# Filler products, and earlier value products, in the first two attention units

### What is the reference?

```python
# attention; the bias comes from a small network on the distance of two positions
scores = q @ k.transpose(0, 1, 3, 2) / sqrt(D)
x = (log1p(abs(i - j)) / log1p(max(i, 1)))[..., None]
scores = scores + (maximum(x @ w1 + b1, 0) @ w2)        # one bias per head
attn = softmax(scores)
out = attn @ v
# experts: e = argmax of the logits of a token
h = maximum(x[e] @ w1[e], 0);  y[e] = gate * (h @ w2[e])
# last layer
result = maximum(maximum(y @ w1, y @ w2), y @ w3) @ w_out
```

### What does the change do?

The code of the first head on TensorE becomes a function of its own. In the first unit, and once behind the first scores of the second, TensorE runs 19 more matmuls (128x128 by 128x512) of the unit's own queries and keys into a bank that is not read. In the second unit the first part of the value products follows the second scores and not the third, and the next two parts move up in the same way. The loop over the other heads keeps its order.

```diff
@@ -697,21 +697,37 @@
                     return turn_gate[:, it, columns]
                 return turn_gate[:, bass.ds(it, 1), columns].rearrange("p a c -> p (a c)")
 
-            def head(it, first):
+            def first_head():
+
+                for s in range(COMB):
+                    scores(0, 0, s + 1)
+                    if s == 0:
+                        pe.wait_ge(bias_sems["evacuated"], BIAS_STEPS - 1)
+                    unread(0, 3 if s < COMB - 1 else 5)
+                scores(0, 1, 0)
+                unread(0, 5)
+                pe.wait_ge(bias_sems["evacuated"], BIAS_STEPS)
+                pe.wait_ge(zeroed, 1)
+                for s in range(COMB):
+                    scores(0, 1, s + 1)
+                    if s + 1 < COMB:
+                        values(0, 0, VALUES[s + 1])
+
+            def unread(u, times):
+
+                for _ in range(times):
+                    nc.tensor.matmul(o_ps[:, QUADRANTS - 1, :], qT[u][0][:, 0:P], kT[u][0][:, 0:BANK], start=True, stop=True)
+
+            def head(it):
                 for u in range(2):
                     previous = (it, 0) if u else (it - 1, 1)
-                    if not (first and u == 0):
-                        scores(it, u, 0)
-                    if first and u == 1:
-                        pe.wait_ge(bias_sems["evacuated"], BIAS_STEPS)
-                        pe.wait_ge(zeroed, 1)
-                    if not first:
-                        values(it - 1, u, VALUES[COMB])
+                    scores(it, u, 0)
+                    values(it - 1, u, VALUES[COMB])
                     for s in range(COMB):
                         scores(it, u, s + 1)
-                        if s == 0 and not first:
+                        if s == 0:
                             outputs(it - 1, u)
-                        if s in VALUES and not (first and u == 0):
+                        else:
                             values(*previous, VALUES[s])
 
             def before_step(pe, s):
@@ -730,11 +746,11 @@
                     scores(0, 0, 0)
 
             bias_tensor(pe, before_step, after_step)
-            head(0, True)
+            first_head()
             pe.wait_ge(turn_gate_in, 16)
             pe.wait_ge(gate_placed, 1)
             with pe.Fori(1, HEADS) as it:
-                head(it, False)
+                head(it)
             values(HEADS - 1, 0, VALUES[COMB])
             values(HEADS - 1, 1, VALUES[1], False)
             outputs(HEADS - 1, 0, True)
```

### What did one profiled run look like?

How to read it: one execution, slowest core, us unless ns; L and a number is a source line. 1 busy time by engine, 2 the same in 40 slices (tenths; PEclk the granted TensorE clock), 3 DMA queues, 4 the chain that set the end, 5 groups by cost and what they waited for, 6 DMA issues and landing times.

```text
span 943.4 us, 25032 instructions
## 1 busy us (share of the span) xinstructions
PE 883.6 (94%) x9803; PEld 757.7 (80%) x9803; DVE 540.2 (57%) x1008; ACT 342.1 (36%) x750; POOL 329.0 (35%) x346
## 2 busy tenths in 40 slices
PE   6877889989998799999999999999999999999998
PEld 3456667777777578888888888889999999999997
DVE  7986989999996764444444654454424142233231
ACT  7974767877775234220002231243010101111000
POOL 0237664324421598640003672776310202010100
PEclk9987999999999899999999999999999999999999
DMA  4779777887766786630002561563110102000001
GB/s 159 271 230 282 197 196 197 207 233 205 196 161 214 262 268 210 192 112 23 24 23 75 165 208 34 159 187 124 50 51 12 57 1 67 1 34 1 34 1 34
DMA packets 71611, 121.59 MB, mean 129 GB/s; under 512 B 26648, under 2 KB 30888, under 8 KB 69496
## 3 DMA queue, kind: packets, MB, share of 16 engines
q1 hardware_dynamic: 47336, 74.50, 27.2%
q10 hardware_dynamic: 18784, 30.56, 11.0%
q0 software_dynamic: 5424, 15.58, 5.0%
HBM read 93.71 MB, written 26.90 MB: 128 GB/s over the span
## 4 chain that ended last, share of the span: by engine, by line
PE 68%; DVE 11%; issue 7%; DMA 4%; POOL 4%; ACT 3%; SPq 1%; DVEq 1%; ACTq 1%; POOLq 0%
PE moe_banks L1573 24%; PE moe_banks L1528 13%; PE moe_banks L1494 13%; PE moe_banks L1590 8%; PE o_ps L675 4%; DVE hid L153 4%; DVE pT L787 3%; POOL slots L1302 3%; PE s_ps L639 2%; PE moe_banks L1512 2%; DVE probs L775 2%; DMA bias<-bias_table 1%; PE moe_banks L1476 1%; DMA bias_table<-staged 1%; DMA x_behind<-x_rows_by_tile,source 1%
## 5 line engine op out<-in xcount | busy, mean ns | idle before, releaser
L1302 POOL TENSOR_TENSOR slots<-x_tok,slots 128x512 fp32r<-128x512 f32 (+1 forms) x116 | 140.8, 1250 | 152.7 <-ACT slots L1393 152.5
L1573 PE MATMUL moe_banks<-yT,slots 128*128 128x384 f32 x1080 | 193.2, 334 | 0.0
L1573 PEld LDWEIGHTS moe_banks<-yT,slots 128*128 128x128 f32 x1080 | 187.9, 188 | 0.5
L1393 ACT CAST slots<-x_tok 128x512 fp32r<-128x512 f32 (+1 forms) x116 | 67.6, 602 | 242.9 <-PE moe_banks L1494 125.1
L1494 PE MATMUL moe_banks<-slots,xT 128*128 x600 | 144.9, 397 | 1.5 <-POOL slots L1302 0.9
L1528 PE MATMUL moe_banks<-slots,hT 128*128 x600 | 140.4, 390 | 1.0 <-POOL slots L1302 0.6
L829 ACT ACTIVATE probs<-probs,negmax 128x576 f32<-128x576 f32 x144 | 111.1, 772 | 61.2 <-DVE negmax L775 59.9
L1528 PEld LDWEIGHTS moe_banks<-slots,hT 128*128 128x128 f32 x600 | 112.5, 188 | 24.8 <-issue 1.6
L1494 PEld LDWEIGHTS moe_banks<-slots,xT 128*128 128x128 f32 x600 | 111.7, 190 | 25.0 <-issue 2.2
L775 DVE CUSTOM_DVE_ANT_0 probs<-s_ps,bias 128x576 f32<-128x576 f32 x144 | 103.4, 751 | 23.7 <-PE s_ps L639 14.4
L675 PE MATMUL o_ps<-pT,v_raw 32*64 32x160 f32 (+1 forms) x4608 | 98.6, 296 | 13.0 <-issue 6.0
(11 more groups left out here) (185 smaller groups left out, 1016.8 us busy)
## 6 DMA issues: line engine op xcount, KB each, us to landing
x_tok<-in_moe_w ACTq DMA_DIRECT2D x96, 256.0 KB, 3.1
v_raw<-in_v SPq DMA_DIRECT2D x64, 288.0 KB, 5.5
bias_table<-staged SPq DMA_DIRECT2D x36, 296.0 KB, 2.8
bias<-bias_table SPq DMA_DIRECT2D x32, 288.0 KB, 5.9
result_rows<-y SPq DMA_DIRECT2D x25, 256.0 KB, 2.0
q_raw<-in_q SPq DMA_DIRECT2D x16, 320.0 KB, 4.0
k_raw<-in_k SPq DMA_DIRECT2D x16, 288.0 KB, 3.1
x_tok<-in_moe_w ACTq DMA_DIRECT2D x24, 192.0 KB, 2.5
```

The costliest lines, as they stand in the source:

```text
L1302: nc.gpsimd.tensor_tensor(rest, raw(n, rows), near.bitcast(F32), ALU.subtract).then_inc(part_done(e, part)[0], 1)
L1393: nc.scalar.copy(near, raw(n, rows)).then_inc(near_done, 1)
L1573: last = nc.tensor.matmul(u_ps[m], final_weight(far, slots, m, d, a, f), yT[:, c, d, :], start=(d == 0 and k == 0), stop=(d == KD - 1 and ...
```

### How long did it take before?

| | before |
|---|---|
| time, median of 3 runs (lowest to highest) | 945.0 us (944.39 to 945.7) |
| the profiled execution | 945.19 us, span 943.4 us |
| TensorE busy | 883.6 us (94%) |
| VectorE busy | 540.2 us (57%) |
| ScalarE busy | 342.1 us (36%) |
| GpSimd busy | 329.0 us (35%) |
| mean granted TensorE clock, 60 to 80 us | 0.59 |
| mean granted TensorE clock, 40 to 60 and 80 to 100 us | 1.00 and 0.98 |
| DMA busy share, 60 to 80 and 80 to 100 us | 0.88 and 0.97 |

### Did it help?

New time over old: 1.0043, so close to no change.

The change makes the kernel slower: 950.39 us (median of 7 runs, 947.51 to 953.3) against 944.59 us of the kernel before (943.58 to 949.16). The ratio over all runs is 1.0043, with a 95% interval of 1.0025 to 1.0061: about 4 us, and from 2.4 to 5.8 us within the interval; the two medians alone lie 5.8 us apart. The profiled execution took 948.2 us, its span is 946.4 us.

What follows compares the result with a forecast made beforehand. The second head's first bias tile, added at 89.31 us, was taken to hold back the faster start. Only 0.4 us, perhaps 1 us, behind it was to come off 945.0 us: 944.6 us, range 942.4 to 947.2 us.

Steps and rivals of the forecast that it cites:

- The fillers keep the clock up: First two units: matmuls fill TensorE's pauses of 0.62 to 1.74 us; second unit's scores take about 1.06 us, not 1.81 us.
- The faster start does not carry on: Second head's first bias addition stays at 89.31 us, waiting for its tile's transfer, which TensorE's faster start does not move.
- The small gain just behind the tile: Scores at 91.16 us could start near 90.1 us; the addition at 92.81 us loses 0.39 us of idle time.
- the end of the sum: Total gain, taken just behind the second head's first bias tile: 0.4 us, perhaps 1 us, of 945.0 us.
- The last bias addition of the second unit: At 85.91 us before; could come some 5 us earlier: four scores at 0.75 us each, 2 us less VectorE waiting.
- The rival that was named for a slower kernel: TensorE idles up to 7 us before 89.31 us, clock falls, costing 2 to 3 us: 947.5 us; slower given 0.20.

### Why was the prediction wrong?

The prediction was 944.6 us, a gain of 0.4 us, most likely within 0.2% of the time before; the kernel became 0.43% slower (ratio 1.0043, 1.0025 to 1.0061; medians 950.39 and 944.59 us).

The main cause of the loss: the 19 filler matmuls are 38 more instructions, and move the boundaries of TensorE's code blocks in the first pass through the loop over the heads. (A block is a packet of 16.3 KB on the queue that loads the code, and holds about 125 matmuls with their weight loads.) TensorE stands still at such a boundary until the next block has been loaded, and the boundaries now lie where that costs more: the pause near 100 us went from 1.35 to 2.97 us, and the one near 118 us from 1.06 to 2.28 us, from behind the last scores of a unit to ahead of them. Behind the first, VectorE waits 4.39 us for its scores where it waited 1.44 us. Forty instructions in an idle stretch at the start of the otherwise untouched kernel cost the same (950.27 against 946.14 us, ratio 1.0043), and the whole change with 216 more instructions there, which put the boundaries back, shows no loss (946.46 us, ratio 1.0003, 0.9988 to 1.0017).

What held:

- The fillers keep the clock up for as long as TensorE runs on. From 60 to 80 us the mean granted clock went from 0.59 to 0.95, and the first three scores of the second unit from 1.81 to 1.06 us.
- The faster start does not carry on. The second head's first bias tile, which was added at 89.31 us, is added at 88.72 us. It did move a little, where the prediction had it stay: it was issued 1.25 us earlier, took 14.36 us where it took 13.71 us, and landed 0.6 us earlier. The runs bear out that this does not show in the time: the change with its boundaries put back shows no gain (ratio 1.0003, 0.9988 to 1.0017), nor do the earlier value products alone (1.0006, 0.9990 to 1.0021).
- The small gain just behind the tile was there, but by luck: VectorE's addition came at 92.11 us and not 92.81 us, TensorE's scores at 90.21 us and not 91.16 us. The gain was to be the addition's 0.39 us of idle time. It kept that 0.39 us; 0.59 of its 0.70 us are the tile's earlier addition.

What failed:

- The step that failed is the end of the sum. It stopped at 0.4 us behind the bias tile and took all later work as unchanged, since the change does not touch the loop. The loop's code did move. The trace of the kernel before already had pauses of 1.35 and 1.06 us there that no semaphore ends, in the middle of groups of value products, and the chain of waits runs through them ("issue"); their price under a shift of 38 instructions was the missing term, and it measured about 4 us (ratio 1.0043; 1.0043 again with 40 idle instructions alone).
- The last bias addition of the second unit was to come 5 us earlier. It came at 85.75 us where it was 85.91 us: TensorE ran into the end of a code block at 75 us and stood for 3.70 us, and the clock fell behind it: the second unit's fourth scores took 1.81 us again, and the mean from 80 to 90 us was 0.75 where it was 0.96. None of this shows in the time, since the bias tile ends later.
- The rival that was named for a slower kernel, a clock that falls while TensorE waits for the bias tile, with 2 to 3 us, was the wrong one. In the changed kernel the clock was 1.00 from 90 to 100 us. It did fall there in the change with its boundaries put back (0.66 from 90 to 100 us), and that kernel was as fast as before; from the tile to the next output products its profile shows 0.24 us more (18.65 against 18.41 us).

What stays open is how the 4 us divide between the two pauses. In the profile of the changed kernel the loss is at the one near 100 us (the way from one output product to the next took 18.75 us there and 15.39 us before), in that of the 40 instructions alone it is at the one near 120 us (18.10 against 15.95 us). Nor is the whole loss seen in one trace: the two profiled executions differ by 3.0 us, 0.8 us of it behind the attention. Why the code packet comes when it does was not tried either: in the changed kernel TensorE reached the boundary near 100 us 1.06 us earlier, and the packet was seen 1.0 us later.

### What carries over to other kernels?

Instructions are not free because they stand in an idle stretch: here 38 more of them moved every later code boundary and cost 0.4%. When a change adds or takes instructions on an engine whose trace shows pauses without a releaser in the middle of equal work, ask first how many instructions lie between these pauses, and where the boundaries will fall. To judge the change itself, time it once with idle instructions that bring the boundaries back to where they were.

### What did the runs show of the hardware that was not expected?

- Between about 75 and 123 us TensorE stops at the end of some blocks of about 250 instructions (125 matmuls and their weight loads), for 1.06 to 3.87 us. A block's packet on the instruction queue has 16.3 KB, and TensorE goes on 2.6 to 3.1 us after the start of the half microsecond in which it is first seen, over seven pauses of two kernels. Code that the loop over the heads has run once is not loaded again: no packet comes from 123 to 285 us.
- The clock often falls behind such a pause, but not always: after the 2.97 us of the changed kernel the scores of 6 matmuls took 1.81 us, and the mean granted clock from 100 to 110 us was 0.83, where it was 1.00 before; after its 2.28 us the same scores took 1.06 us, and the clock from 120 to 130 us was 1.00. With the 40 instructions alone, a pause of 2.13 us was followed by 0.83 there. The half clock that the fillers took out of the first units came back behind some of the longer pauses.
- The first units at half clock cost nothing that these runs can show: with the clock at 0.91 from 60 to 80 us in place of 0.59, and the boundaries put back, the time stayed the same (ratio 1.0003, 0.9988 to 1.0017).
